# The first block's x in two halves, and an earlier place for its squares and its power

**Profile.** One profiled execution on the slowest core, in us unless ns is written; L12 is line 12 of the kernel. 1 busy time (PEld: TensorE's weight loads), 2 busy tenths in 40 slices (PEclk: granted clock), 3 DMA queues, 4 the chain that ended last, 5 costly groups with the idle time before them and its releaser, 6 DMA issues.

```text
span 313.9 us, 6540 instructions
## 1 busy us (share of the span) xinstructions
PE 297.4 (95%) x2627; PEld 242.1 (77%) x2627; DVE 220.2 (70%) x431; ACT 168.8 (54%) x320; POOL 29.9 (10%) x49
## 2 busy tenths in 40 slices
PE   7669999999999999999999999999999999998983
PEld 6568887888888888888888778887888788896461
DVE  4743969685878778758777796687687757874253
ACT  2543565634755656356665564466546556656421
POOL 1366001000100010003401000010010001000000
PEclk9997999999999999999999999999999999999995
DMA  7999200000002000000020002998000000000016
GB/s 185 352 215 204 71 3 1 2 0 2 0 2 67 3 0 2 2 1 2 0 67 2 3 0 57 419 344 252 1 2 1 2 0 2 0 2 3 1 52 237
DMA packets 18737, 20.11 MB, mean 64 GB/s; under 512 B 3345, under 2 KB 15378, under 8 KB 18706
## 3 DMA queue, kind: packets, MB, share of 16 engines
q1 hardware_dynamic: 18034, 19.29, 20.9%
q10 hardware_dynamic: 672, 0.39, 0.6%
HBM read 17.45 MB, written 2.23 MB: 63 GB/s over the span
## 4 chain that ended last, share of the span: by engine, by line
PE 82%; DVE 6%; DMA 4%; issue 2%; ACT 2%; SPq 2%; POOL 1%; DVEq 0%; ACTq 0%; POOLq 0%
PE bank L884 76%; DMA area<-in_moe_w_out 4%; PE bank L925 2%; PE bank L952 2%; DVE hl L741 1%; DVE hid L735 1%; PE bank L974 1%; SPq L327 1%; PE bank L1147 1%; ACT silu L496 1%; DVE area L708 1%; DVE area L876 0%; DVE area L692 0%; POOL wol L398 0%; POOL wvl L398 0%
## 5 line engine op out<-in xcount | busy, mean ns | idle before, releaser
L735 DVE TENSOR_TENSOR hid<-bank,silu 128x512 f32<-128x512 f32 (+1 forms) x108 | 71.1, 659 | 58.0 <-PE bank L884 34.2
L496 ACT ACTIVATE silu<-bank 128x512 f32<-128x512 f32 (+1 forms) x108 | 61.9, 573 | 75.3 <-PE bank L884 74.4
L741 DVE TENSOR_TENSOR hl<-hid,hh 128x512 fp32r<-128x512 f32 (+1 forms) x108 | 70.4, 652 | 0.1
L504 ACT ACTIVATE hh<-hid 128x512 fp32r<-128x512 f32 (+1 forms) x108 | 64.9, 601 | 1.7 <-DVE hid L735 1.7
L884 PE MATMUL bank<-hh,woh 128*128 128x512 f32 (+1 forms) x108 | 44.1, 409 | 0.4 <-DVE hl L741 0.4
L884 PE MATMUL bank<-xh,wgh 128*128 128x512 f32 (+1 forms) x108 | 42.8, 396 | 0.0
L884 PE MATMUL bank<-xh,wvl 128*128 128x512 f32 (+1 forms) x108 | 41.2, 381 | 0.0
L884 PE MATMUL bank<-hh,wol 128*128 128x512 f32 (+1 forms) x108 | 41.1, 381 | 0.0
L884 PE MATMUL bank<-xh,wgl 128*128 128x512 f32 (+1 forms) x108 | 41.0, 380 | 0.0
L884 PE MATMUL bank<-xh,wvh 128*128 128x512 f32 (+1 forms) x108 | 41.0, 380 | 0.0
L884 PE MATMUL bank<-hl,woh 128*128 128x512 f32 (+1 forms) x108 | 41.0, 380 | 0.0
(11 more groups left out here) (133 smaller groups left out, 358.2 us busy)
## 6 DMA issues: line engine op xcount, KB each, us to landing
area<-in_moe_w SPq DMA_DIRECT2D x1, 4096.0 KB, 12.5
area<-in_moe_w SPq DMA_DIRECT2D x8, 512.0 KB, 7.2
q_in<-in_q SPq DMA_DIRECT2D x16, 128.0 KB, 2.6
y_nat<-in_v SPq DMA_DIRECT2D x4, 512.0 KB, 7.6
out<-area SPq DMA_DIRECT2D x8, 256.0 KB, 2.3
area<-in_k SPq DMA_DIRECT2D x14, 128.0 KB, 7.6
area<-in_moe_w_gate SPq DMA_DIRECT2D x1, 768.0 KB, 6.5
area<-in_moe_w_val SPq DMA_DIRECT2D x1, 768.0 KB, 7.8
```

What stands on the lines that cost most here:

```text
L496: act.activation(silu[n][:, 0:w], gate_b[n][:, 0:w], ACT.Silu).then_inc(s_silu_ready, 1)
L504: act.activation(hh[m % NH][:, 0:w], hid[m % 2][:, 0:w], ACT.Copy).then_inc(s_hh_ready, 1)
L735: dve.tensor_tensor(hid[n][:, 0:w], val_b[n][:, 0:w], silu[n][:, 0:w], ALU.mult).then_inc(s_hid_ready, 1)
L741: dve.tensor_tensor(hl[m % NH][:, 0:w], hid[m % 2][:, 0:w], hh[m % NH][:, 0:w].bitcast(F32), ALU.subtract).then_inc(s_hl_ready, 1)
```

**Timings so far.**

| | before |
|---|---|
| time, median of 3 runs | 314.58 us (312.25 to 316.11) |
| the profiled execution's time | 316.01 us |
| its span in the profile | 313.9 us |
| mean granted clock of TensorE | 0.983 |
| busy: TensorE matmul, VectorE, ScalarE, GpSimd | 297.4, 220.2, 168.8, 29.9 us |

**Computes.**

```python
# attention with second-order features, B=4, H=4, S=1088, D=32, r=8; phi(x) has r*r = 64 features
kv  = einsum('bhsf,bhsd->bhfd', phi(k), v)
z   = sum(phi(k), axis=2)
x   = einsum('bhsf,bhfd->bhsd', phi(q), kv) / (einsum('bhsf,bhf->bhs', phi(q), z) + 1e-6)
x   = x.transpose(0, 2, 1, 3).reshape(4352, 128)
# RMS norm and a gated layer, d_ff = 1536
xn  = x / sqrt(mean(x * x, -1) + 1e-6) * rms_g
y   = (silu(xn @ w_gate) * (xn @ w_val)) @ w_out
# soft mixture of 8 experts with 4 slots each, F = 1024
logits = y @ phi
d   = softmax over the tokens;  slot_input = d.T @ y
slot_out = relu(slot_input @ w1[e]) @ w2[e]          # for each expert's 4 slots
out = softmax over the slots(logits) @ slot_out
```

**Patch.** Block 0's x is written by attention in two halves as before (tiles 0 and 1, then 2 and 3), and now its squares, their sums, the normalisation, the transposes (into two banks), the scaling to xh and the subtraction to xl are each done in two halves too; mean and power stay whole. On ScalarE the squares stand ahead of the first w_out piece instead of behind it. On GpSimd the power stands ahead of two weight pieces instead of behind them. The idle products are 16 and 5 instead of 18 and 6. The last 64 keys of batches 1 to 3 are loaded later, from the queue of SyncE, and only those of batch 0 at the start.

```diff
--- before.py
+++ after.py
@@ -232,6 +232,13 @@
         s_xT_ps = sem("xT_ps")
+
+        s_krem0_loaded = sem("krem0_loaded")
+        s_xsq0_ready = sem("xsq0_ready")
+        s_xn0_ready = sem("xn0_ready")
+        s_xT0_ps = sem("xT0_ps")
+        s_xh0_ready = sem("xh0_ready")
+        HH = HT // 2
         s_xh_ready = sem("xh_ready")
         s_xl_ready = sem("xl_ready")
         s_yT_ready = sem("yT_ready")
@@ -347,6 +354,9 @@
                     by_head(k_in[b], k[b], h, k_loaded[b])
                 load_values(b)
                 if b == 1:
+                    for h in range(H):
+                        sp.dma_start(k_rem[h * D:(h + 1) * D, 1:B, :],
+                                     k[1:B, h, TM * P:S, :].rearrange("b (u r) d -> u b (r d)", u=D)).then_inc(s_krem_loaded, 16)
                     sp.dma_start(phi_sb[:, :], phi).then_inc(s_phi_loaded, 16)
             for h in range(H):
                 sp.dma_start(q_rem[h * D:(h + 1) * D, :, :],
@@ -406,11 +416,11 @@
             split_lo(0, 0, wgh, wgl, s_wg_hi, s_wg_lo)
             split_lo(0, 1, wgh, wgl, s_wg_hi, s_wg_lo)
             split_lo(1, 0, wvh, wvl, s_wv_hi, s_wv_lo)
+            inverse_rms(0)
+
+            pool.wait_ge(s_xn_ready, 1)
             split_lo(2, 0, woh, wol, s_wo_hi, s_wo_lo)
             split_lo(1, 1, wvh, wvl, s_wv_hi, s_wv_lo)
-            inverse_rms(0)
-
-            pool.wait_ge(s_xn_ready, 1)
             split_lo(2, 1, woh, wol, s_wo_hi, s_wo_lo)
             split_lo(0, 2, wgh, wgl, s_wg_hi, s_wg_lo)
             split_lo(1, 2, wvh, wvl, s_wv_hi, s_wv_lo)
@@ -450,8 +460,8 @@
                 act.dma_start(k_in[0][h * D:(h + 1) * D, :], k[0, h, 0:TM * P, :].rearrange("(u n) d -> u (n d)", u=D))\
                     .then_inc(k_loaded[0], 16)
             for h in range(H):
-                act.dma_start(k_rem[h * D:(h + 1) * D, :, :],
-                              k[:, h, TM * P:S, :].rearrange("b (u r) d -> u b (r d)", u=D)).then_inc(s_krem_loaded, 16)
+                act.dma_start(k_rem[h * D:(h + 1) * D, 0, :],
+                              k[0, h, TM * P:S, :].rearrange("(u r) d -> u (r d)", u=D)).then_inc(s_krem0_loaded, 16)
             act.wait_ge(s_mhalf_ready, 1)
             act.activation(mhalf_silu[:, :], mhalf[:, :], ACT.Silu)
 
@@ -467,10 +477,24 @@
 
             def squares(jn):
                 nt = width(jn) // P
+                if jn == 0:
+                    act.wait_ge(s_x_ready, 1)
+                    act.activation(x_sq[:, 0:HH, :], x_at[:, 0:HH, :], ACT.Square).then_inc(s_xsq0_ready, 1)
+                    act.wait_ge(s_x_ready, 2)
+                    act.activation(x_sq[:, HH:HT, :], x_at[:, HH:HT, :], ACT.Square).then_inc(s_xsq_ready, 1)
+                    return
                 act.wait_ge(s_x_ready, 2 * jn + 2)
                 act.activation(x_sq[:, 0:nt, :], x_at[:, 0:nt, :], ACT.Square).then_inc(s_xsq_ready, 1)
 
             def scaled_T(jn, n):
+                if jn == 0:
+                    act.wait_ge(s_xT0_ps, 1)
+                    act.activation(xh[n][:, 0:HH * P], bank_a[:, 0:HH * P], ACT.Copy, scale=g_col[:, 0:1])\
+                        .then_inc(s_xh0_ready, 1)
+                    act.wait_ge(s_xT_ps, 1)
+                    act.activation(xh[n][:, HH * P:W], bank_c[:, 0:HH * P], ACT.Copy, scale=g_col[:, 0:1])\
+                        .then_inc(s_xh_ready, 1)
+                    return
                 act.wait_ge(s_xT_ps, jn + 1)
                 act.activation(xh[n][:, 0:width(jn)], bank_a[:, 0:width(jn)], ACT.Copy, scale=g_col[:, 0:1])\
                     .then_inc(s_xh_ready, 1)
@@ -551,9 +575,9 @@
             split_hi(0, 1, s_wg_loaded, wgh, s_wg_hi)
             features_T(0)
             split_hi(1, 0, s_wv_loaded, wvh, s_wv_hi)
-            split_hi(2, 0, s_wo_loaded, woh, s_wo_hi)
             split_hi(1, 1, s_wv_loaded, wvh, s_wv_hi)
             squares(0)
+            split_hi(2, 0, s_wo_loaded, woh, s_wo_hi)
             split_hi(2, 1, s_wo_loaded, woh, s_wo_hi)
             split_hi(0, 2, s_wg_loaded, wgh, s_wg_hi)
             split_hi(1, 2, s_wv_loaded, wvh, s_wv_hi)
@@ -655,8 +679,7 @@
                 dst = kT[:, 0:TM * P].rearrange("p (t u i) -> p i t u", t=TM, i=P // D)
                 ins = dve.transpose(dst[:, :, t0:t1, :], src[:, :, t0:t1, :])
                 if g == NG - 1:
-                    if b == 0:
-                        dve.wait_ge(s_krem_loaded, 16 * H)
+                    dve.wait_ge(s_krem0_loaded if b == 0 else s_krem_loaded, 16 * H)
                     ins = dve.transpose(kT[:, TM * P:TM * P + SR].rearrange("p (u r) -> p r u", r=REM),
                                         k_rem[:, b, :].rearrange("p (r d) -> p r d", r=REM))
                 ins.then_inc(s_kT_ready, 1)
@@ -695,8 +718,12 @@
 
             def mean_square(jn):
                 nt = width(jn) // P
+                if jn == 0:
+                    dve.wait_ge(s_xsq0_ready, 1)
+                    dve.tensor_reduce(ssq[:, 0:HH], x_sq[:, 0:HH, :], axis=AX.X, op=ALU.add)
+                t0 = HH if jn == 0 else 0
                 dve.wait_ge(s_xsq_ready, jn + 1)
-                dve.tensor_reduce(ssq[:, 0:nt], x_sq[:, 0:nt, :], axis=AX.X, op=ALU.add).then_inc(s_ssq_ready, 1)
+                dve.tensor_reduce(ssq[:, t0:nt], x_sq[:, t0:nt, :], axis=AX.X, op=ALU.add).then_inc(s_ssq_ready, 1)
                 dve.wait_ge(s_ssq_ready, jn + 1)
                 dve.tensor_scalar(msq[:, 0:nt], ssq[:, 0:nt], 1.0 / DM, EPS_RMS, ALU.mult, ALU.add).then_inc(s_msq_ready, 1)
 
@@ -705,11 +732,20 @@
                 dve.wait_ge(s_rstd_ready, jn + 1)
                 if later(jn):
                     dve.wait_ge(s_xT_ps, jn)
-                dve.tensor_tensor(x_n[:, 0:nt, :], x_at[:, 0:nt, :],
-                                      rstd[:, 0:nt].unsqueeze(2).to_broadcast([P, nt, P]), ALU.mult).then_inc(s_xn_ready, 1)
+                for t0, t1, done in (((0, HH, s_xn0_ready), (HH, HT, s_xn_ready)) if jn == 0 else ((0, nt, s_xn_ready),)):
+                    dve.tensor_tensor(x_n[:, t0:t1, :], x_at[:, t0:t1, :],
+                                      rstd[:, t0:t1].unsqueeze(2).to_broadcast([P, t1 - t0, P]), ALU.mult).then_inc(done, 1)
 
             def split_x(jn, n):
                 w = width(jn)
+                if jn == 0:
+                    dve.wait_ge(s_xh0_ready, 1)
+                    dve.scalar_tensor_tensor(xl[n][:, 0:HH * P], bank_a[:, 0:HH * P], g_col[:, 0:1],
+                                             xh[n][:, 0:HH * P].bitcast(F32), ALU.mult, ALU.subtract)
+                    dve.wait_ge(s_xh_ready, 1)
+                    dve.scalar_tensor_tensor(xl[n][:, HH * P:W], bank_c[:, 0:HH * P], g_col[:, 0:1],
+                                             xh[n][:, HH * P:W].bitcast(F32), ALU.mult, ALU.subtract).then_inc(s_xl_ready, 1)
+                    return
                 dve.wait_ge(s_xh_ready, jn + 1)
                 dve.scalar_tensor_tensor(xl[n][:, 0:w], bank_a[:, 0:w], g_col[:, 0:1], xh[n][:, 0:w].bitcast(F32),
                                          ALU.mult, ALU.subtract).then_inc(s_xl_ready, 1)
@@ -947,6 +983,13 @@
                 ins.then_inc(s_nd_ps, 1)
 
             def normalised_T(jn):
+                if jn == 0:
+                    for h, ready, done in ((0, s_xn0_ready, s_xT0_ps), (1, s_xn_ready, s_xT_ps)):
+                        pe.wait_ge(ready, 1)
+                        for t in range(HH):
+                            ins = pe.transpose((bank_a, bank_c)[h][:, t * P:(t + 1) * P], x_n[:, HH * h + t, :], ident[:, :])
+                        ins.then_inc(done, 1)
+                    return
                 pe.wait_ge(s_xn_ready, jn + 1)
                 for t in range(width(jn) // P):
                     ins = pe.transpose(bank_a[:, t * P:(t + 1) * P], x_n[:, t, :], ident[:, :])
@@ -1081,9 +1124,9 @@
             features_T(0)
             moments(0, range(NG - 1, NG))
             attention(0, 0)
-            keep_clock(18, bank[2])
+            keep_clock(16, bank[2])
             normalised_T(0)
-            keep_clock(6, bank[2])
+            keep_clock(5, bank[2])
             whole_block(0, 0, 0, first=True)
             for b in range(1, B):
                 whole_block(b * 2 - 1, 1, b)
```

**Predicted.** At the start TensorE does not bound the kernel but waits for the first block's x. Gains of 1.5, 1.05, 0.8 and 0.75 us start the gate 4.1 us earlier, key packets perhaps 0.2: 310.3 us, between 308.0 and 312.9.

**Outcome.** The edit saved 0.62% of the run time.

The changed kernel took 311.99 us (median of 20 runs, 311.33 to 314.86), the kernel before 314.37 us beside it (20 runs, 312.25 to 317.11). The ratio is 0.9938, with a 95% interval of 0.9916 to 0.996: about 2.0 us faster (1.3 to 2.6), where 4.3 us were forecast.

What follows compares the result with a forecast made beforehand.

Steps and rivals of the forecast that it cites:

- the halves behind the transposes: Block 0, after the transposes: scaling and splitting in halves takes about 0.8 us instead of 1.56, giving another 0.75 us.
- the key loads: Start of the kernel: fewer 256-byte key packets ahead of q and v may give 0.2 us more.
- The first gate product: TensorE, block 0: five idle products end just behind xl, near 22.8 us, so the gate starts 4.1 us earlier.
- squares end sooner behind x: ScalarE, block 0: the squares' second half runs at 18.5 to 18.85 us, ahead of weight pieces, giving 1.5 us.
- reduction, mean, GpSimd piece out of the way: Block 0, behind the squares: reduction and mean end at 19.4 us, the power at 20.45, giving 1.05 us.
- normalisation: Block 0, behind the power: it stays near 0.7 us.
- transposes, short at the high clock: TensorE, block 0: only two transposes, at the high clock, stay behind the normalisation, about 0.3 us: 0.8 us less.
- idle products no longer behind xl: TensorE, ahead of the gate: five idle products end just behind xl, near 22.8 us; gain entered as 0.
- x complete sooner: Attention's x ahead of block 0: 0.2 us sooner, by the key loads.
- The gain stays to the end: From the first gate product on, TensorE is nearly full to the end, so the whole gain stays.
- The slower outcome: First block: TensorE waits, its clock stays low some 15 us more, time near 321 us; slower by over 2%: 0.02.

**Why the prediction was wrong.**

**Main cause of the measured outcome.** The kernel is faster because of the order on ScalarE and GpSimd: with the two moves alone, squares ahead of w_out's piece and the power ahead of two GpSimd pieces, the time fell to 0.9942 of the kernel before (0.9912 to 0.9972), as with the whole change (0.9938). With everything but the order it stayed at 1.0009 (0.9968 to 1.0051).

**The step that failed: the terms were read off one long execution, and two of them were too large.** The forecast took 4.3 us off the median of all runs, 314.58 us, but every term was worked out from one profiled execution of 316.01 us, which lies 1.6 us above the median of 20 runs (314.37). Its span was 313.9 us, where 75 other executions of the same kernel have a median of 312.4 and only 12 are as long. From one profiled execution to the other the time fell by 4.0 us (316.01 to 311.97), between the medians by 2.4 us. In the one that was read, attention's x was 0.7 us late, by chance: in another execution of the unchanged kernel it was complete at 17.72 us, as in the changed one (17.71), not at 18.44. And TensorE, idle for 2.5 us, had fallen to half clock (1.2 GHz), which stretched the transposes from 0.6 to 1.12 us and the idle products behind them to 0.4 us past the ready xl. The forecast counted the low clock as a price paid each time, and it is not: with everything but the order changed, 2.90 us of idle time were followed by none of it. Its size on the average was not too large: the forecast held about 0.5 us of clock, in the transposes, and when 28 idle products instead of 18 filled that gap and nothing else was changed, the time fell by 0.3% (0.9 us). How the rest of the 1.6 us is spread over the terms is not shown.

The two terms that were too large are the halves behind the transposes (0.75 us forecast, 0.02 us in the traces) and the key loads (0.2 us forecast, nothing or a loss). Together they account for 0.9 of the about 2 us that were missing.

**The first gate product came out by luck.** It was forecast near 22.8 us and started at 22.81, but from an x complete 0.73 us sooner than the forecast had it. From x to the gate product 4.4 us were forecast and 5.10 measured. The late x of the first execution and 0.39 us of idle products that no longer stood behind xl stand in the table for what the halves did not bring.

The sum, term by term, in the two profiled executions:

| term | forecast, us | in the two traces, us |
|---|---|---|
| squares end sooner behind x | 1.5 | 1.45 |
| reduction, mean, GpSimd piece out of the way | 1.05 | 0.92 |
| normalisation | 0 | -0.08 |
| transposes, short at the high clock | 0.8 | 0.69 |
| scaling and splitting in halves | 0.75 | 0.02 |
| idle products no longer behind xl | 0 | 0.39 |
| x complete sooner | 0.2, by the key loads | 0.73, by the execution |
| first gate product sooner | 4.1 to 4.3 | 4.12 |

**Squares, mean and power: right.** In the two profiled executions the squares and what follows up to the power gave 1.45 and 0.92 us of the 1.5 and 1.05 forecast. The mean's operation on four columns took 0.81 us before, ending with GpSimd's weight piece at 21.9 us, and 0.17 us after, with no piece beside it.

**Halves behind the transposes: mis-sized.** The forecast named the exception itself, that ScalarE's moved weight pieces may hold the first half, and this is what the trace shows: from the last transpose to xl it is 1.54 us after and 1.56 before. ScalarE takes the first half of xh at 21.39 us, right behind its last weight piece of 20.87. The other traces bear this out. With w_out's piece done early (started at 18.14 us) the stretch is 1.16 us, with it late (19.05) it is 1.89, and with the old order, where no piece stands there, it is 1.16. So the halves are worth 0.4 us there at best in these traces, and the order that frees the squares from w_out's late load can put the same wait ahead of xh. Where the halves pay every time is ahead of the power: from x to the start of the power 1.19 us, against 1.66 us with the order alone. With the key loads as before, in the same rounds, halves and shorter idle runs made 311.53 us of 312.93 (0.9915 and 0.9942 of the kernel before, with intervals that overlap).

**Key loads: wrong in sign or nothing.** 0.2 us of gain were forecast. Moved alone, they made the kernel slower, 1.0067 (1.0027 to 1.0106), with 2.96 us of idle time and half clock from there to beyond the first gate products. Put back in the changed kernel, in the same rounds, they gave 311.53 us against 311.93, within the uncertainty. Why more idle time or a longer fall comes of them isn't shown.

**The gain stays to the end: nearly right.** Of the 4.1 us at the first gate product, 3.8 are left at the end of block 0's layer and 4.1 at that of block 5's. Block 0 gave back 0.3 us, and the traces have it back later. GpSimd's weight pieces now run into it, and VectorE's subtraction for hl took 1.07 and 1.06 us beside them instead of 0.68. That this made the 0.3 us was not tried.

**The other side.** The slower outcome, at 321 us, rested on TensorE waiting inside block 0 at the low clock. In both traces of the changed kernel the clock is 1.00 until 300 us, so this did not happen there. 5 of its 32 executions show a mean clock of 0.984 or less and a median span of 312.3 us against 309.5 of all. In which stage they lose it is not shown: the clock also falls near the end of every trace, and where it fell at 301 instead of 303 us, the last products took 6.1 instead of 5.4 us.

**A term that the forecast did not have.** Behind the last product the span ends after 4.54 us instead of 5.34. The five traces with neither halves nor moved key loads have 5.10 to 5.34 us there, the six with one or both 3.93 to 4.57 us, and one of the last store instructions on SyncE's queue takes over 1.4 us in the first and none over 0.6 us in the others. Why the edits do that is open.

In all: the order alone saved 0.58% (1.8 us, interval 0.9 to 2.8), half clock included; filling the gap alone saved 0.9 us, so by these two numbers about as much is left to the shorter path. Halves and shorter idle runs add somewhat under 1 us, part of it at the end of the span, and the moved loads may take some of it back. The whole change measured 2.0 us by the ratio and 2.4 us between the medians, not the 4.3 read off one trace.

**What to carry to other kernels.**

A trace is one draw. Before its idle times and clock are put into a sum, set the profiled execution's time beside the median: if it is above it, part of what the trace shows as recoverable may not be there in most executions. Taken off the profiled time instead of the median, the same 4.3 us would have given 311.7 us, near the measured 311.99, though partly by the luck told above. Where an engine takes its work in program order, look first for operations off the path (weight pieces that wait for a late load) that stand ahead of the path's, on the helpers too; moving them brought by itself as much as the whole change measured. It is not free: the late piece can then hold the next operation of the path, as it held xh here. And test every part of a bundled change by itself: one of them here, the moved key loads, cheap and plausible, was a loss alone.

**What the runs showed of the hardware.**

The granted clock after an idle stretch differs from execution to execution. TensorE idle for 2.5 us was followed by over 3 us at half clock (in the kernel before), 2.96 us by over 6 us of it (with the key loads moved alone), and 2.90 us by none of it (the changed kernel with the old order). The length of the stretch alone does not say what it costs. The Trainium skill (TensorE: Matmul & The Clock Gate, What's actually happening) says that the monitor's windows run on freely and do not start with the kernel, so that the point of change varies from run to run. By that rule equal gaps have unequal prices, and these three executions agree.

Two engines that share nothing in the program can hold each other: VectorE's 4-column operation for the mean took 0.81 to 0.96 us in the five traces with a GpSimd weight piece beside it, and 0.17 us in the six without. The Trainium skill (SBUF — State Buffer, Who interferes with whom) says that VectorE and GpSimd share one pair of ports under an exclusive lock; the end of the long operation at 21.92 us, right behind that of the piece at 21.89 (the kernel before), agrees, and so do the other four traces, in which the two ends lie 0.02 to 0.03 us apart.

The granted clock falls near the end too: in all eleven traces it goes to 0.50 between 301 and 307 us. A mean clock of an execution holds both falls, so that it does not tell by itself what a gap at the start did.
